# A convolution and a gated layer on one core: TensorE's 128-row matmuls put as pairs of 64-row ones

## What was changed

Every matmul of the main part contracts 64 rows, one on the lower 64 partitions and one on the upper 64, in two different PSUM banks. The weights are kept in three tiles: rows 0 to 63 of gate under rows 64 to 127 of value, the other halves the same way, and both tails. Gate is computed on the lower rows and value on the upper ones. x^T is kept a second time with its halves exchanged, and its tail in both halves; ScalarE makes these copies. A slot has nine pairs of up matmuls in place of ten matmuls, and eight pairs of down matmuls in place of eight matmuls: the lower rows work on token tile p while the upper rows work on tile p+2, and for the second half of a slot's down projection they change places, behind a semaphore of TensorE's own (bank_left). The transposes move from slot 10 to slot 8, and three steps of the convolution move into the group before.

```diff
-CONV_IN_SLOT = [2, 1, 1, 1, 2, 1, 1, 2, 1, 1, 0, 0]
-XT_SLOT = 10
+CONV_AHEAD = [0, 0, 0, 0, 0, 0, 0, 0, 0, 1, 1, 1]
+CONV_IN_SLOT = [2, 1, 1, 1, 2, 1, 1, 1, 0, 0, 0, 0]
+XT_SLOT = 8
...
+        def twin_swap(act, src, dst):
+
+            nc.scalar.copy(dst[UPPER, :], src[LOWER, :])
+            nc.scalar.copy(dst[LOWER, :], src[UPPER, :]).then_inc(x_twin, 1)
+
+        def twin_hi(act, g, par):
+            act.wait_ge(xt_hi_done, 2 * g + 2)
+            twin_swap(act, xt_hi[par], swap_hi[par])
+            nc.scalar.copy(tail_hi[par][UPPER, :], tail_hi[par][LOWER, :]).then_inc(x_twin, 1)
+
+        def twin_lo(act, g, par):
+            act.wait_ge(xt_split, 2 * g + 2)
+            twin_swap(act, xt_lo[par], swap_lo[par])
+            nc.scalar.copy(tail_lo[par][UPPER, :], tail_lo[par][LOWER, :]).then_inc(x_twin, 1)
...
             def transposes(g, par):
...
+                for i in range(GT + GT // 2):
+                    src = attn_main[:, i, :] if i < GT else attn_tail[:, (i - GT) * P:(i - GT + 1) * P]
+                    for rows, dst in ((LOWER, gate_ps[b]), (UPPER, value_ps[b])):
+                        last = nc.tensor.transpose(dst[:, i * HALF:(i + 1) * HALF], src[rows, :],
+                                                   ident[rows, rows])
                 last.then_inc(xt_ready, 1)
...
-                for i, (dst, ready, taken) in enumerate(((gate_ps[b], gate_ready, silu_done),
-                                                         (value_ps[b], value_ready, hid_done))):
-                    if j > XT_SLOT:
-                        pe.wait_ge(taken, q)
-                    elif j > 0 and not (first and j < 2):
-                        pe.wait_ge(taken, q - 1)
-                    nc.tensor.matmul(dst, up_hi[i][:, cols], xt_hi[par][:], start=True, stop=False)
-                    nc.tensor.matmul(dst, up_lo[i][:, cols], xt_hi[par][:], start=False, stop=False)
...
-                    nc.tensor.matmul(dst, up_hi[i][:, cols], xt_lo[par][:], start=False, stop=False)
...
-                    nc.tensor.matmul(dst, tail_hi[i][:, cols], xt_tail[par][:], start=False, stop=False)
-                    nc.tensor.matmul(dst, tail_lo[i][:, cols], xt_tail[par][:], start=False,
-                                     stop=True).then_inc(ready, 1)
+
+                def both(w, x, start=False, stop=False):
+
+                    g = nc.tensor.matmul(gate_ps[b], w[LOWER, cols], x[LOWER, :], start=start, stop=stop)
+                    v = nc.tensor.matmul(value_ps[b], w[UPPER, cols], x[UPPER, :], start=start, stop=stop)
...
+                both(up_hi[0], xt_hi[par], start=True)
+                both(up_lo[0], xt_hi[par])
...
+                both(up_hi[1], swap_hi[par])
+                both(up_lo[1], swap_hi[par])
...
+                both(up_hi[2], tail_hi[par])
+                both(up_lo[2], tail_hi[par])
...
+                both(up_hi[0], xt_lo[par])
...
+                both(up_hi[1], swap_lo[par])
...
+                both(up_hi[2], tail_lo[par], stop=True)
 
             def down(n, j, first=False):
...
-                for t in range(GT):
-                    rows = slice(t * P, (t + 1) * P)
-                    nc.tensor.matmul(down_ps[:, t, 0:2 * D], hid_hi[j % RING][:, rows], w,
-                                     start=j == 0, stop=False)
-                    last = nc.tensor.matmul(down_ps[:, t, 0:D], hid_lo[j % RING][:, rows], w[:, 0:D],
-                                            start=False, stop=j == MT - 1)
+
+                def both(p, hid_part, width, start, stop):
+
+                    return [nc.tensor.matmul(down_ps[:, t, 0:width], hid_part[rows, t * P:(t + 1) * P],
+                                             w[rows, 0:width], start=start, stop=stop)
+                            for rows, t in ((LOWER, p), (UPPER, (p + 2) % GT))]
+
+
+
+                for i in range(GT):
+                    p = (i + 2 * (j % 2)) % GT
+                    if i >= GT // 2:
+                        pe.wait_ge(bank_left, GT * slot(n, j) + 2 * (i - 1))
+                    both(p, hid_hi[j % RING], 2 * D, start=j == 0 and i < GT // 2, stop=False)
+                    pair = both(p, hid_lo[j % RING], D, start=False, stop=j == MT - 1 and i >= GT // 2)
+                    if i < GT // 2:
+                        for last in pair:
+                            last.then_inc(bank_left, 1)
+                last = pair[-1]
                 last.then_inc(down_done, 1)
```

More of the change, by code:

```diff
@@ L59 @@
 LAST_MUL = 10
-CONV_IN_SLOT = [2, 1, 1, 1, 2, 1, 1, 2, 1, 1, 0, 0]
-XT_SLOT = 10
+CONV_AHEAD = [0, 0, 0, 0, 0, 0, 0, 0, 0, 1, 1, 1]
+CONV_IN_SLOT = [2, 1, 1, 1, 2, 1, 1, 1, 0, 0, 0, 0]
+CONV_OF_FIRST = [1, 2, 2, 2, 2, 2, 1, 1, 0, 0, 0, 0]
+AHEAD_SLOT = 9
+XT_SLOT = 8
 DOWN_IN_SLOT = [(-3, -2), (-1,), (), (0,), (1,), (2,), (3,), (4,), (5,), (6,), (7,), (8,)]
@@ L77 @@
 LATE = (NG - EARLY) // LATE_GROUPS
-MAX_AT, SUB_AT, EXP_AT, SUM_AT, NORM_AT = (0, 6), (0, 9), (1, 2), (1, 6), (1, 9)
+MAX_AT, SUB_AT, EXP_AT, SUM_AT, NORM_AT = (0, 2), (0, 5), (1, 2), (1, 5), (1, 7)
 PEELED = 3
@@ L88 @@
 DOWN_ROWS = MT // DOWN_PIECES
-PE_PIECES = 4 + DOWN_PIECES
+UP_PIECES = 3
+PE_PIECES = UP_PIECES + DOWN_PIECES
 BANKS = 8
+HALF = P // 2
+LOWER, UPPER = slice(0, HALF), slice(HALF, P)
 def build(nc, x, weight_gen, w_gate, w_val, w_out, out):
@@ L106, in sem @@
             return ctx.enter_context(nc.semaphore(name))
-        up_raw = [sb(f"up_raw{i}", [P, F]) for i in range(2)]
-        tail_raw = [sb(f"tail_raw{i}", [P, F]) for i in range(2)]
+        up_raw = [sb(f"up_raw{i}", [P, F]) for i in range(UP_PIECES)]
         down_raw = sb("down_raw", [P, MT, D])
[L112 to L115, removed]
+        up_hi = [sb(f"up_hi{i}", [P, F], F32R) for i in range(UP_PIECES)]
+        up_lo = [sb(f"up_lo{i}", [P, F], F32R) for i in range(UP_PIECES)]
         down_w = sb("down_w", [P, MT, 2 * D], F32R)
@@ L130, in build @@
         xt_lo = [sb(f"xt_lo{i}", [P, GCOLS], F32R) for i in range(2)]
-        xt_tail = [sb(f"xt_tail{i}", [P, GCOLS], F32R) for i in range(2)]
+        swap_hi = [sb(f"swap_hi{i}", [P, GCOLS], F32R) for i in range(2)]
+        swap_lo = [sb(f"swap_lo{i}", [P, GCOLS], F32R) for i in range(2)]
+        tail_hi = [sb(f"tail_hi{i}", [P, GCOLS], F32R) for i in range(2)]
+        tail_lo = [sb(f"tail_lo{i}", [P, GCOLS], F32R) for i in range(2)]
         silu = [sb(f"silu{i}", [P, GCOLS]) for i in range(2)]
@@ L140, in build @@
         ps = ctx.enter_context(nc.psum_tensor("ps", [P, 8 * 512], F32))
-        gate_ps = [ps[:, i * 512:(i + 1) * 512] for i in (0, 1)]
-        value_ps = [ps[:, i * 512:(i + 1) * 512] for i in (2, 3)]
+        gate_ps = [ps[:, i * 512:(i + 1) * 512] for i in (0, 2)]
+        value_ps = [ps[:, i * 512:(i + 1) * 512] for i in (1, 3)]
         diff_ps = [ps[:, i * 512:i * 512 + WCOLS] for i in range(BANKS)]
@@ L165, in build @@
         xt_split = sem("xt_split")
+        x_twin = sem("x_twin")
         gate_ready = sem("gate_ready")
@@ L172, in build @@
         down_done = sem("down_done")
+        bank_left = sem("bank_left")
         out_copied = sem("out_copied")
@@ L186, in slot, with up_pieces @@
             return n * MT + j
-        def up_piece(c, i, tail):
+        def up_pieces(c):
             cols = slice(c * WCOLS, (c + 1) * WCOLS)
[L191 to L195, removed]
+            return [(up_raw[i][:, cols], up_hi[i][:, cols], up_lo[i][:, cols]) for i in range(UP_PIECES)]
         def down_piece(c):
@@ L202, in split_xt_hi, with main_columns, tail_columns @@
         def split_xt_hi(act, g, par):
[L204 to L207, removed]
+            main, tails = xt_tiles(g, par)
+            act.wait_ge(xt_ready, g + 1)
+            nc.scalar.copy(main_columns(xt_hi[par]), main).then_inc(xt_hi_done, 1)
             for h in range(2):
-                src, dst = tail_half(tail, par, h)
-                last = nc.scalar.copy(dst, src)
+                last = nc.scalar.copy(tail_columns(tail_hi[par], h), tails[h])
             last.then_inc(xt_hi_done, 1)
[L213 to L219, removed]
+        def twin_swap(act, src, dst):
[9 more added lines that the diff above has]
+            nc.scalar.copy(tail_lo[par][UPPER, :], tail_lo[par][LOWER, :]).then_inc(x_twin, 1)
+        def main_columns(tile):
+            return tile[:].rearrange("p (t v c) -> p v t c", v=2, c=HALF)
+        def tail_columns(tile, h):
+            return tile[LOWER, :].rearrange("p (u h v c) -> p v u h c", h=2, v=2, c=HALF)[:, :, :, h, :]
         def softmax_tiles(g, count):
@@ L231, in bank, with xt_bank @@
             return (par + j + (j > XT_SLOT)) % 2
+        def xt_bank(g, par):
+            return 1 if isinstance(g, int) and g == 0 else par
         def xt_tiles(g, par):
-            b = 1 if isinstance(g, int) and g == 0 else par
-            return gate_ps[b], value_ps[b]
+            pair = ps[:, 0:4 * 512].rearrange("p (b v c) -> p b v c", v=2, b=2)[:, xt_bank(g, par)]
```

(144 more changed lines are left out.)

## The computation

```python
w = exp(weight_gen - max(weight_gen, axis=-1)); w = w / (sum(w, axis=-1) + 1e-9)
# causal convolution with 7 taps per token and head (8 heads of 24 channels)
attn[b, s, h, g] = sum_k w[b, s, h, k] * x_pad[b, s + k, h, g]
x = attn.reshape(16384, 192)
g = x @ w_gate                                  # 192 x 1536
silu = g * (1 / (1 + exp(-g)))
val = x @ w_val                                 # 192 x 1536
out = (silu * val) @ w_out                      # 1536 x 192
```

## Baseline

| | before |
|---|---|
| time, median of 3 runs | 1373.41 us (1373.38 to 1373.98) |
| the profiled execution's own time | 1373.73 us |
| its span | 1371.9 us |
| TensorE matmul busy | 1353.1 us, 99% |
| TensorE weight load busy | 1183.9 us, 86% |
| VectorE busy | 986.1 us, 72% |
| ScalarE busy | 530.9 us, 39% |
| granted TensorE clock | 0.999 |

### Profiler output for the unedited kernel

One profiled execution on the slowest core, in us unless ns is written; L12 is line 12 of the kernel. 1 busy time (PEld: TensorE's weight loads), 2 busy tenths in 40 slices (PEclk: granted clock), 3 DMA queues, 4 the chain that ended last, 5 costly groups with the idle time before them and its releaser, 6 DMA issues.

```text
span 1371.9 us, 19991 instructions
## 1 busy us (share of the span) xinstructions
PE 1353.1 (99%) x7134; PEld 1183.9 (86%) x7134; DVE 986.1 (72%) x1398; ACT 530.9 (39%) x949; POOL 23.8 (2%) x32
## 2 busy tenths in 40 slices
PE   5999999999999999999999999999999999999998
PEld 4888888888888888888888888888888888888887
DVE  7887677777776777767777668777687776677653
ACT  5443343333433334333343333433334333333332
POOL 4200000000000000000000000000000000000000
PEclk9999999999999999999999999999999999999999
DMA  9110110110101101101101011011011011010000
GB/s 290 59 41 12 40 40 29 40 40 13 40 33 37 40 13 40 40 29 41 41 12 40 34 37 40 12 41 40 30 40 38 14 40 36 33 40 12 11 12 12
DMA packets 13591, 52.67 MB, mean 38 GB/s; under 512 B 1488, under 2 KB 5072, under 8 KB 13392
## 3 DMA queue, kind: packets, MB, share of 16 engines
q1 hardware_dynamic: 13520, 52.04, 11.1%
HBM read 39.45 MB, written 12.58 MB: 38 GB/s over the span
## 4 chain that ended last, share of the span: by engine, by line
PE 99%; DMA 0%; SPq 0%; DVE 0%; ACT 0%; issue 0%
PE ps L395 21%; PE ps L375 13%; PE ps L383 13%; PE ps L376 13%; PE ps L379 13%; PE ps L384 13%; PE ps L397 10%; PE ps L347 1%; PE ps L417 1%; PE ps L351 0%; DMA tail_raw<-in_moe_w_val 0%; PE ps L418 0%; SPq L263 0%; DVE out_sb L613 0%; SPq L261 0%
## 5 line engine op out<-in xcount | busy, mean ns | idle before, releaser
L504 ACT ACTIVATE silu<-ps 128x512 f32<-128x512 f32 x384 | 229.5, 598 | 726.6 <-PE ps L384 703.2
L649 DVE TENSOR_TENSOR hid<-ps,silu 128x512 f32<-128x512 f32 x384 | 264.8, 690 | 332.7 <-PE ps L384 301.1
L395 PE MATMUL ps<-down_w,hid_hi 128*128 128x384 f32 x1536 | 454.1, 353 | 0.0
L397 PE MATMUL ps<-down_w,hid_lo 128*128 128x192 f32 x1536 | 385.1, 251 | 0.0
L375 PE MATMUL ps<-xt_hi,up_hi 128*128 128x512 f32 x768 | 311.0, 405 | 0.5 <-ACT xt_hi L206 0.5
L397 PEld LDWEIGHTS ps<-down_w,hid_lo 128*128 128x128 f32 x1536 | 292.2, 190 | 14.8
L383 PE MATMUL ps<-xt_tail,tail_hi 128*128 128x512 f32 x768 | 303.1, 395 | 0.4 <-DVE xt_tail L599 0.4
L376 PE MATMUL ps<-xt_hi,up_lo 128*128 128x512 f32 x768 | 301.8, 393 | 0.0
L395 PEld LDWEIGHTS ps<-down_w,hid_hi 128*128 128x128 f32 x1536 | 288.4, 188 | 15.1
L379 PE MATMUL ps<-xt_lo,up_hi 128*128 128x512 f32 x768 | 301.4, 392 | 0.0
L384 PE MATMUL ps<-xt_tail,tail_lo 128*128 128x512 f32 x768 | 299.3, 390 | 0.0
(11 more groups left out here) (58 smaller groups left out, 357.4 us busy)
## 6 DMA issues: line engine op xcount, KB each, us to landing
slab<-in_x SPq DMA_DIRECT2D x30, 960.0 KB
out<-out_sb SPq DMA_DIRECT2D x32, 384.0 KB, 2.3
probs<-in_weight_gen SPq DMA_DIRECT2D x1, 3136.0 KB, 14.9
slab<-in_x SPq DMA_DIRECT2D x2, 840.0 KB
down_raw<-in_moe_w_out SPq DMA_DIRECT2D x1, 1152.0 KB, 9.4
up_raw<-in_moe_w_gate SPq DMA_DIRECT2D x4, 192.0 KB, 8.9
tail_raw<-in_moe_w_gate SPq DMA_DIRECT2D x8, 96.0 KB, 8.7
up_raw<-in_moe_w_val SPq DMA_DIRECT2D x4, 192.0 KB, 8.6
```

The costliest lines, as they stand in the source:

```text
L395: nc.tensor.matmul(down_ps[:, t, 0:2 * D], hid_hi[j % RING][:, rows], w, start=j == 0, stop=False)
L397: last = nc.tensor.matmul(down_ps[:, t, 0:D], hid_lo[j % RING][:, rows], w[:, 0:D], start=False, stop=j == MT - 1)
L504: nc.scalar.activation(silu[j % 2][:], gate_ps[bank(par, j)], ACT.Silu).then_inc(silu_done, 1)
L649: nc.vector.tensor_tensor(hid[j % RING][:], value_ps[bank(par, j)], silu[j % 2][:], ALU.mult).then_inc(hid_done, 1)
```

## Forecast, written ahead of the run

TensorE was taken to bound the kernel everywhere, so only its slot counted: 1373 us less 89 us for the up part plus 19 us for the down part gave 1303 us, with a range of 1275 to 1410 us.

## On the chip

Run time went down by 3.4%.

The changed kernel takes 1327.08 us (median of 4 runs, 1326.47 to 1327.61) against 1373.7 us before in the same comparison: a ratio of 0.966, 95% interval 0.9643 to 0.9676. It is 46.6 us faster. The forecast was 1303 us, a gain of 70 us.

A forecast was written before the change was run, and what follows sets the result against it.

The forecast's parts named there:

- TensorE bounds the kernel, and only its slot counts: Whole kernel: the chain of waits is 99% TensorE's own; added ScalarE copies, about 3.6 us a group, fall on an engine 39% busy.
- The up part saves one pass in ten, 89 us: Up matmuls of each slot: pairs run side by side, nine times 0.233 us, saving 0.233 us a slot, 89 us.
- The down part pays 0.05 us a slot, 19 us, for twice the weight loads and for the wait in its middle: Down matmuls of each slot: doubled loads and the mid-slot wait on TensorE's own semaphore add an estimated 0.05 us, 19 us overall.
- The rival, in which the weight loads of the two halves queue at 0.11 us each and the kernel ends at 1533 us: Down pairs: each costs at least 0.22 us, eight 1.76 us in place of 1.11; 1533 us; slower overall had chance 0.29.
- its milder form at 1380 us: Down pairs: queued weight loads take 0.085 us each, ending at 1380 us, near no change; no chance of its own.

## Review

### Why the prediction was right in its direction and 24 us short

**The main cause.** The kernel is 46.6 us faster because the two 64-row matmuls of a pair run side by side on TensorE, which bounds it: a pair costs 0.233 us, what one 128-row matmul cost, and a slot needs nine in place of ten. A tenth pair put back took the time to 1410.4 us, above the 1373.7 us of before. With the same matmuls in another order, nine of gate and then nine of value, the time was 1763.8 us, and gate's matmuls, where they ran alone, still started 0.23 us apart: a 64-row matmul is no cheaper by itself.

**TensorE bounds the kernel, and only its slot counts.** Mostly right: the chain of work that ended last was 99% TensorE's own before, and TensorE is busy for 97% of the span after. But the prediction put the waits on other engines at nothing, because ScalarE is busy for only 39% and the next x^T is started two slots sooner; it did not look at VectorE. That step failed. VectorE must now end the convolution two slots sooner, and it is late: the gaps in TensorE's up part grew from 0.7 to 19.8 us. Of these, 15.7 us stand ahead of the last up pair before the transposes, which waits for the last convolution step: 10.9 us in nine groups, seven of which have softmax work on VectorE too, and 4.9 us in 22 others, 0.22 us each. The other 4.0 us lie in the first group, where TensorE also waits for the exchanged copies of x^T and for VectorE's hidden product. With the convolution steps moved one slot ahead the kernel took 1319.7 us, 7.4 us less: the deadline was part of it, and so was VectorE's want of slack in the groups with softmax work, where waits for the hidden product came up in their place.

**The up part saves one pass in ten, 89 us.** Right. Without the gaps it fell from 895.2 to 805.0 us, 90.2 us. The Trainium skill says the same of the mechanism: its page "TensorEngine Tiling (Array Packing)", section "Tiling Modes", states that different tiles can load weights and multiply in parallel, and the starts within 0.01 us of each other agree.

**The down part pays 0.05 us a slot, 19 us, for twice the weight loads and for the wait in its middle.** The term was mis-sized, and half of its reason was wrong. The down part cost 32.9 us more, 0.086 us a slot. Twice the loads cost nothing to be seen: two loads start together, and with the wait taken out (and half of the down contraction counted twice, so that no bank changes hands) the pairs kept the 0.20 and 0.09 us of single matmuls. The wait does cost: the weight load behind it comes 0.23 us after the one before (704.88 to 705.11 us), where others come after 0.17 us, and the third 384-column pair takes 0.247 us in place of 0.196, which is 0.051 us a slot or 19.6 us. That the estimate of 19 us meets this figure is luck, as it was meant for loads and wait together and worked out from neither. With the wait taken out, 22.4 us of down time went, and 14.8 us of the whole; 4.7 us of the 22.4 stood at the heads of the program's loop, where the next slot started some 0.3 us late, and the slot behind the transposes gave 1.8 us back. With the halves kept in place but the wait left in, the time was 1327.0 us, so the exchange of banks costs nothing beside the wait. Without the wait the down part was still 11.0 us over before: 3.7 us are waits for the hidden product in the first group, and most of the rest stands next to the transposes, where the first down matmul takes 0.26 us in place of 0.17 (2.7 us) and the slot that follows starts late (3.4 us).

**Transposes were left out of the sum.** They gave 7.3 us: the six 128-row ones of a group took 0.58 us before (605.52 to 606.10 us in one group), the twelve 64-row ones take 0.33 us (704.18 to 704.51 us). A part of that is paid back in the down part, as just said.

**The rival, in which the weight loads of the two halves queue at 0.11 us each and the kernel ends at 1533 us,** did not come about, nor its milder form at 1380 us: the loads of a pair start within 0.01 us of each other in 93% of the down pairs, and never over 0.08 us apart.

Together: 1373.7 - 90.2 (passes) + 19.1 (gaps in the up part) + 32.9 (down) - 7.3 (transposes) - 0.9 (start) = 1327.3 us. The forecast was short by 24 us: 19.1 us of gaps in the up part and 13.7 us of the down part that the sum did not have, less some 9 us from the transposes, the start and a slightly larger saving of passes.

### What to carry to other kernels

Where a contraction is not a multiple of 128 rows, pairs of 64-row matmuls in different banks can save the passes that its remainder costs, as long as neighbours in the program stand on different rows; count passes of the array, since neither the matmul nor the weight load gets cheaper. A wait in the middle of a run of short matmuls is priced by the weight load that it holds back, so it may be worth putting other work between the producer and the wait, which no run here tried. And when a stage starts earlier, move the deadline of whatever feeds it in your sum, in the group where that engine has most to do and not at its average share.

### What was not expected of the hardware

The two halves of the array need not start in the order of the program. With gate's nine matmuls written ahead of value's nine, value's first started at 900.58 us while gate's seventh to ninth, earlier in the program, started at 900.80, 901.04 and 901.26 us. The Trainium skill, in "TensorE: Matmul & The Clock Gate", "Part 3: Packing small matmuls — row/col tiling", states that matmuls begin and end strictly in program order; these starts differ from it, and the measurement decides. No run here shows what sets how far one half can be ahead; in 365 of the 384 slots it was three matmuls, in the others fewer.

Twice the weight loads were not slower: two loads of 64 rows start together, and the next two follow 0.11 us later, as single loads of 128 rows did.

TensorE's wait on itself cost more than the pair behind it. At the heads of the loop the next slot started some 0.41 us after the last down pair in place of 0.09 us, 4.7 us in all, although the profile shows nothing that TensorE waited for there; without the wait this was gone. The reason stays open.
